# w_out's split divided between ScalarE and VectorE, and its third and fourth token tiles moved to other PSUM banks

**Profiler page.** The page is one execution under the profiler, slowest core; times in us unless marked ns, Lnnn a source line. Parts: engine busy times, 40 slices in busy tenths (PEclk is TensorE's granted clock), DMA queues, the critical chain, the costliest instruction groups (busy, mean ns, idle before and its releaser), DMA issues.

```text
span 532.0 us, 15352 instructions
## 1 busy us (share of the span) xinstructions
PE 519.9 (98%) x6203; PEld 480.2 (90%) x6203; DVE 331.0 (62%) x815; ACT 284.0 (53%) x779; POOL 130.6 (25%) x149
## 2 busy tenths in 40 slices
PE   8799999999999999999989999999999999999997
PEld 6478999999999999999989999977997899789975
DVE  5769986658657567656563737983397039807910
ACT  4389287295393691781960812661474047416720
POOL 9129972022031140130231797200000000000000
PEclk9999999999999999999998999999999999999999
DMA  9883334243242331431006136001300130010011
GB/s 200 193 274 59 72 85 67 56 100 68 78 67 58 90 62 43 91 69 52 25 4 248 45 87 207 2 0 60 108 1 19 61 108 0 27 53 0 0 39 59
DMA packets 98622, 39.07 MB, mean 73 GB/s; under 512 B 90952, under 2 KB 91134, under 8 KB 98558
## 3 DMA queue, kind: packets, MB, share of 16 engines
q1 hardware_dynamic: 93992, 33.09, 25.1%
q0 software_dynamic: 1824, 4.44, 2.6%
q10 hardware_dynamic: 2742, 0.66, 0.8%
HBM read 28.72 MB, written 9.44 MB: 72 GB/s over the span
## 4 chain that ended last, share of the span: by engine, by line
PE 77%; DVE 11%; ACT 4%; issue 3%; POOL 3%; DMA 1%; ACTq 0%; POOLq 0%; DVEq 0%
PE ps L773 17%; PE ps L763 14%; PE ps L660 8%; PE ps L661 8%; PE ps L662 8%; PE ps L711 6%; PE ps L712 6%; PE ps L713 6%; DVE cbuf L1225 2%; PE ps L547 2%; PE ps L605 2%; POOL vs L353 2%; ACT sm L807 2%; DMA vs<-in_v_dram 1%; DVE wb_hi L1105 1%
## 5 line engine op out<-in xcount | busy, mean ns | idle before, releaser
L483 POOL TENSOR_TENSOR k_lo<-k,k_hi 128x288 fp32r<-128x288 f32 x64 | 60.9, 956 | 191.8 <-ACT k_hi L826 191.8
L1225 DVE SCALAR_TENSOR_TENSOR cbuf<-hbuf,cols_c,cbuf 128x576 f32<-128x576 f32 x64 | 56.4, 883 | 61.1 <-ACT cbuf L923 60.0
L711 PE MATMUL ps<-k_hi,wb_hi 128*128 128x288 f32 x256 | 76.6, 299 | 0.0
L712 PE MATMUL ps<-k_lo,wb_hi 128*128 128x288 f32 x256 | 76.2, 298 | 0.0
L713 PE MATMUL ps<-k_hi,wb_lo 128*128 128x288 f32 x256 | 76.2, 297 | 0.0
L660 PE MATMUL ps<-xk_hi,wa_hi 128*128 128x288 f32 x224 | 67.0, 299 | 0.0
L661 PE MATMUL ps<-xk_lo,wa_hi 128*128 128x288 f32 x224 | 66.1, 295 | 0.0
L662 PE MATMUL ps<-xk_hi,wa_lo 128*128 128x288 f32 x224 | 66.0, 295 | 0.0
L773 PE MATMUL ps<-wb_hi,g_hi 128*128 128x512 f32 x144 | 57.7, 401 | 1.2 <-DVE g_lo L1240 1.0
L773 PE MATMUL ps<-wb_hi,g_lo 128*128 128x512 f32 x144 | 57.1, 396 | 0.0
L773 PE MATMUL ps<-wb_lo,g_hi 128*128 128x512 f32 x144 | 56.6, 393 | 0.0
(11 more groups left out here) (107 smaller groups left out, 1198.6 us busy)
## 6 DMA issues: line engine op xcount, KB each, us to landing
x2d<-x2s SPq DMA_DIRECT2D x8, 576.0 KB, 3.4
x2raw<-x2d SPq DMA_DIRECT2D x4, 1152.0 KB, 5.3
out_dram<-ob SPq DMA_DIRECT2D x16, 256.0 KB, 2.0
raw<-in_q_dram SPq DMA_DIRECT2D x96, 36.0 KB, 2.0
raw<-in_k_dram SPq DMA_DIRECT2D x96, 36.0 KB, 2.0
wk_raw<-in_moe_w_k_dram SPq DMA_DIRECT2D x4, 512.0 KB, 9.5
wv_raw<-in_moe_w_v_dram SPq DMA_DIRECT2D x4, 512.0 KB, 5.0
ws<-in_moe_w_in_dram POOLq DMA_DIRECT2D x4, 512.0 KB, 7.3
```

The lines of the kernel that those rows point to most:

```text
L483: nc.gpsimd.tensor_tensor(k2_lo[:, m], k2[:, m % K2RING], k2_hi[:, m].bitcast(F32), ALU.subtract).then_inc(k2_done, 1)
L711: nc.tensor.matmul(dst, wb_hi[:, f, cols], k2_hi[:, f, :], start=(f == 0), stop=False)
L712: nc.tensor.matmul(dst, wb_hi[:, f, cols], k2_lo[:, f, :], start=False, stop=False)
L1225: nc.vector.scalar_tensor_tensor(out=c, in0=h[:, o:o + S], scalar=conv[:, o, m:m + 1], in1=c, op0=ALU.mult, op1=ALU.add).then_inc(conv_ste ...
```

**Starting point.**

- median of 3 runs: 534.13 us (533.36 to 536.32)
- the profiled execution, its own time: 533.82 us
- span of its profile: 532.0 us
- granted TensorE clock: 0.996
- PE busy: 519.9 us, 98%
- DVE busy: 331.0 us, 62%
- ACT busy: 284.0 us, 53%
- POOL busy: 130.6 us, 25%
- DVE L1225, one convolution step (128x576), mean of 64: 883 ns
- ACT L917, ReLU (128x576), mean of 32: 651 ns
- ACT L950, token tile from PSUM (128x512), mean of 18: 587 ns

**Task.**

```python
def _moe2_ref(x, w_in, conv_w, w_out):        # x (4, 576, 512), w_in (512, 1024), w_out (1024, 512)
    h = np.maximum(x @ w_in, 0.0)
    hp = np.concatenate([zeros, h, zeros], axis=1)          # one token of padding at each end
    conv_out = np.zeros_like(h)
    for k in range(3):
        conv_out += conv_w[k][None, None, :] * hp[:, k:k + S, :]
    gate = 1.0 / (1.0 + np.exp(-conv_out))
    return (h * gate @ w_out).astype(np.float32)
```

**Patch.** w_out's four staged pieces get their high parts from ScalarE, once the last tile of the second layer is done, and their low parts from VectorE; GpSimd only keeps w_in's. The third and fourth token tiles of a batch go to banks 4 and 5, the third slot of w_in's ring, and a fifth one to bank 6. The waits follow from that: w_in's third channel tile of the next batch waits until the token tiles are copied out, and the third token tile waits for the ReLU of the sixth channel tile.

```diff
-        OUT_BANK = 2 * GRING
+        OUT_BANKS = (2 * GRING, 2 * GRING + 1, 2 * GRING - 2, 2 * GRING - 1, 2 * GRING)
...
-        WI_IN, WO_IN = W1_POOL + KT, W1_POOL + W2
+        WI_IN = W1_POOL + KT
+        WO_IN = W2 - KT
...
@@ GpSimd
-            for i in range(W2):
+            for i in range(KT):
                 low_w2(i)
                 if i + WRING < W2:
                     load_w2(i + WRING)
@@ TensorE
                     if m == 1:
                         pe.wait_ge(gated, KT * NH)
+                    if m == GRING - 1:
+                        wait(pe, ob_done, outs)
...
-                pe.wait_ge(w_lo_done, WO_IN)
+                pe.wait_ge(wo_lo_done, WO_IN)
...
-                        mm = nc.tensor.matmul(ps[:, OUT_BANK + t % 2, :], g[:, f, toks], w[:, f, :],
+                        mm = nc.tensor.matmul(ps[:, OUT_BANKS[t], :], g[:, f, toks], w[:, f, :],
...
                 for t in range(2, NT[e]):
-                    wait(pe, ob_done, outs + t - 1)
+                    if t == 2:
+                        wait(pe, h_done, FT * (b + 2) - 2)
+                    if t == 4:
+                        wait(pe, ob_done, outs + 1)
@@ ScalarE
             act.wait_ge(o_copied, block_at(NH))
+            act.wait_ge(tile_done, TILES * NH)
+            for i in range(KT, W2):
+                _, hi, _ = weights2[i]
+                act.wait_ge(w2_loaded[i % WRING], 16 * (i // WRING + 1))
+                nc.scalar.copy(hi, staged(i, hi)).then_inc(wo_hi_done, 1)
...
-                    nc.scalar.copy(ob[:, t], ps[:, OUT_BANK + t % 2, :]).then_inc(ob_done, 1)
+                    nc.scalar.copy(ob[:, t], ps[:, OUT_BANKS[t], :]).then_inc(ob_done, 1)
@@ VectorE
-            dve.wait_ge(tile_done, TILES * NH)
             for i in range(KT, W2):
-                high_w2(i)
+                _, hi, lo = weights2[i]
+                dve.wait_ge(wo_hi_done, i - KT + 1)
+                nc.vector.tensor_tensor(lo, staged(i, hi), hi.bitcast(F32), ALU.subtract).then_inc(wo_lo_done, 1)
```

More of the change, by code:

```diff
@@ L188, in attention_channel_mix_gated_conv @@
         w2_loaded = [sem(f"w2_loaded{i}") for i in range(WRING)]
-        w2_hi_done = sem("w2_hi_done")
+        w2_hi_done, wo_hi_done, wo_lo_done = sem("w2_hi_done"), sem("wo_hi_done"), sem("wo_lo_done")
         wv_hi_dve, wv_lo_dve = sem("wv_hi_dve"), sem("wv_lo_dve")
```

**Predicted.** TensorE was taken to bound the kernel, gains being time it issues nothing. Terms 2.07 + 3 x 0.28 = 2.9 us saved took 534.13 to 531.2 us (0.54%), range 530.0 to 532.6.

**Effect.** New time over old: 0.9946, so faster.

| | before | after |
|---|---|---|
| median of 6 runs each | 534.77 us (533.36 to 536.32) | 531.42 us (529.54 to 532.68) |
| the profiled execution, its own time | 533.82 us | 531.16 us |
| span of its profile | 532.0 us | 529.3 us |
| POOL busy | 130.6 us | 119.3 us |
| DVE busy | 331.0 us | 325.3 us |

The ratio is 0.9946, with a 95% interval of 0.9925 to 0.9968: faster, by 0.3 to 0.75%. The two medians themselves lie 3.35 us apart, 0.63%.

A forecast was written before the change was run, and what follows sets the result against it.

The forecast's parts named there:

- The first batch's delay by VectorE: First batch: VectorE copies w_out's high parts, then runs four convolution steps in 7.41 us while GpSimd subtracts; 1.8 us extra.
- The wait for a bank: Third token tile waits for ScalarE to empty bank 6; about 0.3 us per batch, 0.28 in the sum.
- The 2.07: First batch's whole loss on TensorE, in us: 49.98 measured against 47.91 needed.
- The three bank waits: Bank 6 waits of the second, third and fourth batches, entered in the sum as 3 x 0.28 us.
- What was said to cost nothing: ScalarE's copies delaying the first ReLU about 1 us, needed only at TensorE's fourth tile; token tiles in banks 4 and 5.
- slack that the prediction only argued: TensorE's w_in tiles come every 3.19 us, VectorE needs about 2.95 each, so the lead stays.
- The shared banks 4 and 5: Next batch's third channel tile comes 6.4 us after the last token tile, a copy takes 0.6; adverse case 0.7 us per batch.
- faster by over 0.5%: Outcome class for the whole kernel, given chance 0.54; within 0.5% had 0.43, slower 0.03.

**Why the prediction was right.**

The main cause is that TensorE, which sets the time, stood idle for two reasons in the third layer, a late VectorE in the first batch (1.60 us) and a wait for a PSUM bank in each of the four (0.32 us each), and the change removes both. From the first w_in matmul to the last copy the third layer took 205.73 us before and 202.65 after, 3.08 less; 2.9 us were predicted, and the measured ratio is 0.9946 (0.9925 to 0.9968), with a median of 531.42 us for the 531.2 predicted. That the median came so near is partly luck: six runs spread from 529.54 to 532.68 us.

**The first batch's delay by VectorE.** The prediction said that the first batch lost 1.8 us because VectorE copied w_out's high parts and then ran its first convolution steps beside GpSimd's subtractions. With the new split alone, all token tiles in their old banks, the first batch fell from 49.81 to 48.21 us, 1.60 less, and the others stayed. With the banks alone, TensorE's weight loads still waited 2.1 us for VectorE's low parts and the first batch took 49.47 us. The mechanism is right, and so are the times it was worked out with: ScalarE's copies were to end near 328 us, VectorE's subtractions near 329.5 and the four steps near 333, and they ended at 327.8, 329.6 and 333.4. The delay was more than copies standing first: two of four copies and two convolution steps lasted 2.85 to 2.95 us each instead of 0.69 and 0.82, each as long as one GpSimd subtraction. With the low parts back on GpSimd and nothing of the split on VectorE, the four steps still took 7.83 us; with the whole split on VectorE and GpSimd idle they took 3.25 us, and the layer was as fast as with the full change (202.66 us). So it was not needed to use ScalarE; what was needed was to keep GpSimd off, or VectorE's program free, one of the two.

**The wait for a bank.** The prediction took 0.28 us per batch from each batch's length less the pure pace of its matmuls. From the first w_out matmul of the second batch to the next batch's first w_in matmul it was 426.88 - 398.56 = 28.32 us before and 424.91 - 396.92 = 27.99 after; the third batch's went from 22.71 to 22.40 and the fourth's, to the last copy, from 28.52 to 28.20. The first batch's, which VectorE disturbed before, took 22.72 us with the new split and the old banks and 22.40 with the full change. That is 0.32 us each, 1.28 for four, for 1.12 predicted. With only the third token tile moved, the layer took the same 202.65 us: the fourth tile's bank had been free long before.

**The sum, term by term.** Measured: 1.60 (split) + 1.28 (banks) + 0.20 = 3.08 us. The 0.20 are w_in stages that took 25.49 us before and 25.39 after in the second and third batches. They seem to go with the waits: in the nine traces, six of the nine w_in stages that follow a batch in which TensorE waited took 25.49 or 25.50 us, and none of the eighteen that follow a batch without a wait (all 25.39). What makes the 0.1 us is open. The prediction's sum was 2.07 us for the first batch, its own bank wait in it, and 0.28 for each of the other three. The 2.07 was too large by 0.15 against the measured 49.81 - 47.89 = 1.92, mainly because it subtracted a start in the timeline (323.26) from one in the chain (373.24), while the timeline has 373.07 for the latter. The three bank waits were too small by 3 x 0.04 = 0.12, so these two errors nearly cancelled, which is luck. What is left between the predicted 2.91 and 3.08 is the 0.20 of the w_in stages less the 0.03 of those two.

**What was said to cost nothing.** ScalarE's four copies took 3.89 us for the estimated 4.6 and delayed the first ReLU by 0.56 us (327.67 - 323.64 = 4.03 us after the batch's start, against 326.73 - 323.26 = 3.47 before), less than the 1 us predicted. With each copy made twice the first ReLU came 8.4 us after the start and the batch still took 47.89 us. The reason is slack that the prediction only argued: VectorE needs 2.9 us for a channel tile and TensorE 3.2, so a late VectorE gains on it. It delivers its last low part 22.0 us after the end of its first four steps, and TensorE wants that part 35.2 us after the batch's start. So TensorE waited only when the four steps ended later than 13.2 us after the start, and beyond that every microsecond counted (14.8 us: 1.6 lost; 16.3 us: 3.1 lost). The shared banks 4 and 5 added no wait for the next batch's third channel tile; TensorE has no wait at all left in the third layer of the changed kernel's profile.

**How far the measurement bears it.** 3.08 us are 0.58% of 534 us. The first w_in matmul comes between 322.5 and 325.1 us in traces of kernels that do the same work up to it, so single runs scatter by as much as the effect; the interval of the ratio has both sides of 0.995, and the probability of about a half for "faster by over 0.5%" fits that.

**What to carry to other kernels.**

An idle engine isn't free to use when a busy one has to take turns with it: before work is given to GpSimd, look one instruction at a time at what VectorE's instructions take beside it, since a mean over the kernel (883 ns here) hides steps of 2.9 us. A delay at the start of a pipeline costs only what is left of it after the faster stage has caught up, so find the point at which the bounding engine needs the last product and measure backwards from there. When two token tiles are interleaved in two banks and the rest follow one by one, as here, only the third has a copy directly ahead of it; one more bank for it took the whole wait away.

**What the runs showed of the hardware.**

VectorE and GpSimd took turns, instruction by instruction. With the split on both, a VectorE copy of 128x1024 from SBUF to SBUF went from 0.69 to 2.88 us and a convolution step of 128x576 from 0.82 to 2.85 and 2.95 us, while GpSimd's subtraction took 2.75 to 2.92 us instead of 2.39. GpSimd lost 0.4 to 0.5 us per instruction, VectorE 2.0 to 2.2: the short copy and the convolution step both came to last about as long as one subtraction, which looks like waiting for the other's instruction and not like a shared bandwidth. This agrees with the Trainium skill, "SBUF — State Buffer", section "SBUF: two separate sides", which describes the pair of ports that the two engines share as an exclusive lock held for a whole instruction, taken also by a VectorE operation with two SBUF inputs against a GpSimd operation that reads SBUF. ScalarE was not touched by either: its four copies of 128x1024 took 3.89 us with VectorE subtracting beside it and the same 3.89 us with GpSimd subtracting, 1.04 to 1.05 us each, as with both of them idle.

A semaphore wait that looks hidden can cost a third of a microsecond. TensorE had three matmuls, 0.70 us, to issue between the last matmul of the first token tile and its need for that tile's bank, and ScalarE's copy takes 0.59 us. In the trace of before:

```profile
360.61 0.40 PE L773 MATMUL ps<-wb_hi,g_lo 128*128 128x512 f32 x1
...
361.31 0.40 PE L773 MATMUL ps<-wb_hi,g_lo 128*128 128x512 f32 x1
361.76 0.50 PE L773 MATMUL ps<-wb_hi,g_hi 128*128 128x512 f32 x1
362.10 0.40 PE L773 MATMUL ps<-wb_lo,g_hi 128*128 128x512 f32 x1
```

The last matmul of the first tile starts at 360.61, the last of the second at 361.31, the third tile's first at 361.76 and its second at 362.10. The last two distances are 0.45 and 0.34 us where the others are 0.23, which is the 0.32 us lost in each batch. The copy would have fitted into 0.70 us alone. But the first tile's last matmul ends 0.40 us after its start (the profile models these ends), the copy begins some 0.10 us later, takes 0.60 here, and TensorE starts 0.04 us after its end. These are 1.14 us, where four distances of 0.2336 from the first tile's last matmul to the third tile's first are 0.93: the third tile starts 0.21 us late. The second matmul after the wait comes another 0.11 us late.
